# Recurrence kernel: transposes of a and of v with z made from 64 rows at a time, each row half into its own bank

**Profile.** How to read it: one execution, slowest core, us unless ns; L and a number is a source line. 1 busy time by engine, 2 the same in 40 slices (tenths; PEclk the granted TensorE clock), 3 DMA queues, 4 the chain that set the end, 5 groups by cost and what they waited for, 6 DMA issues and landing times.

```text
span 1034.5 us, 29780 instructions
## 1 busy us (share of the span) xinstructions
PE 953.1 (92%) x12330; PEld 803.8 (78%) x12330; DVE 512.3 (50%) x705; ACT 390.0 (38%) x719; POOL 450.6 (44%) x629
## 2 busy tenths in 40 slices
PE   5647999999988888998999999999999999999998
PEld 4536878888876677776888888888888888888887
DVE  7896776677643542895243324332433243234321
ACT  2114555555554554563233323331333133324321
POOL 4585595959587960332133123321332233123311
PEclk9886999999998999999999999999999999999999
DMA  6764667675645541561000100010001000100000
GB/s 103 117 115 69 137 104 146 104 142 100 135 85 114 113 83 29 170 182 39 1 27 1 31 1 26 0 30 0 25 0 30 0 25 0 30 0 26 1 0 26
DMA packets 242915, 61.27 MB, mean 59 GB/s; under 512 B 223728, under 2 KB 238832, under 8 KB 242800
## 3 DMA queue, kind: packets, MB, share of 16 engines
q1 hardware_dynamic: 147760, 44.86, 19.5%
q10 hardware_dynamic: 95040, 14.76, 8.8%
HBM read 44.89 MB, written 14.68 MB: 58 GB/s over the span
## 4 chain that ended last, share of the span: by engine, by line
PE 60%; SPq 17%; DVE 6%; issue 6%; POOL 4%; DMA 3%; ACT 2%; ACTq 2%; DVEq 0%; POOLq 0%
PE ring L1225 22%; PE acc L1225 17%; PE ring L1235 8%; SPq L266 8%; PE acc L1291 4%; PE ring L1267 3%; SPq L349 3%; SPq L304 2%; SPq L363 2%; POOL sysX L455 2%; ACTq L269 2%; POOL prod L451 1%; PE single L488 1%; PE pair L685 1%; DVE xsum L934 1%
## 5 line engine op out<-in xcount | busy, mean ns | idle before, releaser
L1413 POOL TENSOR_TENSOR hid_lo<-sq,hid_hi 128x512 fp32r<-128x512 f32 x132 | 173.9, 1318 | 444.3 <-ACT hid_hi L1352 444.3
L451 POOL TENSOR_TENSOR prod<-sysX 128x220 f32<-128x220 f32 (+14 forms) x191 | 98.2, 514 | 70.2 <-DMA sysX<-systems 51.1
L1464 DVE TENSOR_SCALAR clip<-ring 128x512 f32<-128x512 f32 x96 | 66.1, 689 | 116.8 <-PE ring L1235 113.9
L455 POOL TENSOR_TENSOR sysX<-sysX,prod 128x220 f32<-128x220 f32 (+14 forms) x191 | 111.9, 586 | 15.0
L1352 ACT CAST hid_hi<-sq 128x512 fp32r<-128x512 f32 x132 | 82.0, 621 | 95.4 <-DVE sq L1470 73.6
L1376 ACT ACTIVATE sq<-clip 128x512 f32<-128x512 f32 x96 | 60.7, 632 | 131.5 <-DVE clip L1464 129.7
L1470 DVE SCALAR_TENSOR_TENSOR sq<-clip,sq 128x512 f32<-128x512 f32 x96 | 70.7, 736 | 60.1 <-ACT sq L1376 60.1
L1495 DVE TENSOR_TENSOR sq<-ring,clip 128x512 f32<-128x512 f32 x36 | 24.9, 692 | 120.3 <-PE ring L1235 98.0
L1225 PE MATMUL acc<-hid_hi,wout_hi 128*128 128x512 f32 x192 | 75.9, 395 | 4.8 <-POOL hid_lo L1413 4.5
L1398 ACT COPY clip<-ring 128x512 f32<-128x512 f32 x36 | 21.2, 589 | 153.6 <-PE ring L1235 153.6
L1225 PE MATMUL ring<-x_hi,win_hi 128*128 128x512 f32 x192 | 75.0, 390 | 0.8 <-DVE settled L1567 0.8
(11 more groups left out here) (167 smaller groups left out, 2162.1 us busy)
## 6 DMA issues: line engine op xcount, KB each, us to landing
nat_r<-in_r_dram SPq DMA_DIRECT2D x96, 40.0 KB, 2.9
nat_k<-in_k_dram ACTq DMA_DIRECT2D x48, 80.0 KB, 3.1
vz<-in_v_dram SPq DMA_DIRECT2D x96, 40.0 KB
xT<-yT SPq DMA_DIRECT2D x96, 40.0 KB
out_dram<-res SPq DMA_DIRECT2D x24, 160.0 KB, 1.8
inverses_T<-sysX SPq DMA_DIRECT2D x7, 512.0 KB, 4.2
nat_w<-in_w_dram ACTq DMA_DIRECT2D x44, 80.0 KB
nat_a<-in_a_dram ACTq DMA_DIRECT2D x44, 80.0 KB, 3.3
```

What stands on the lines that cost most here:

```text
L451: g_.tensor_tensor(some, X[:, 0:j, j:j + 1].to_broadcast([P, j, rest]), X[:, j:j + 1, j + 1:BLK].to_broadcast([P, j, rest]), ALU.mult)\
L455: g_.tensor_tensor(X[:, 0:j, j + 1:BLK], X[:, 0:j, j + 1:BLK], some, ALU.add)\
L1413: nc.gpsimd.tensor_tensor(hid[at % HB][1][:, :], sq[at % 2][:, :], f32(hid[at % HB][0][:, :]), ALU.subtract)\
L1464: nc.vector.tensor_scalar(clip[f % 2][:, :], ring[(f + 2) % 4][:, :], -1.0, None, ALU.max).then_inc(clipped, 1)
```

**Starting point.**

- median of 3 runs: 1037.09 us (1036.91 to 1039.21)
- span of the profiled execution (its own records): 1034.5 us
- busy over the span: TensorE / weight loads: 953.1 us (92%) / 803.8 us (78%)
- busy over the span: VectorE / ScalarE / GpSimd: 512.3 / 390.0 / 450.6 us

**Computes.**

```python
for t in range(S):                                   # one 40x40 state per batch and head
    y[:, :, t] = einsum('bhd,bhde->bhe', rt, state)
    Sa = einsum('bhde,bhe->bhd', state, at)
    state = state * wt[:, :, None, :] - einsum('bhd,bhe->bhde', Sa, bt)
    state = state + einsum('bhd,bhe->bhde', vt, kt)
x = y.transpose(0, 2, 1, 3).reshape(3072, 320)
h = x @ w_in                                         # 320 x 2048
x = where(h >= 1, h, where(h <= -1, 0, (h + 1)**2 / 4)) @ w_out
out = maximum(maximum(x @ w1, x @ w2), x @ w3) @ w_last   # 768 wide
```

**Modification.** The transposes of a (`a_`, so far the general `from_input`) and of v with z (`vz_`) take one row half at a time. One transpose of 128 rows into one bank becomes two of 64 rows, the first half into bank 0 and the second into bank 1 of the same tile, as the transposes of k (`k_`) have it already. The evictions read the new layout; what they write, and how many elements, stays. The order of the work stays too.

```diff
+        def by_half(ps):
+            return ps[:, :, 0:HP * CH].rearrange("r j (p t) -> r p j t", p=HP)
...
+            def a_(g):
+                need(loaded["a"][g % NATS["a"]], loads_of("a", g))
+                ps = begin("a", g)
+                x = padded_nat["a"][g % NATS["a"]]
+                for p in range(HP):
+                    for j in range(2):
+                        last = nc.tensor.transpose(ps[:, j, p * CH:(p + 1) * CH],
+                                                   x[rows(j), p, :, :].rearrange("t s e -> t (s e)"),
+                                                   ident[rows(j), rows(j)])
+                last.then_inc(done["a"], 1)
...
                 for j in range(2):
                     for m in range(HP):
                         s, q = divmod(m, 2)
-                        src = vz[g % NATS["v"]][:, 0, j, s, 2 * q:2 * q + 2, :]
-                        last = nc.tensor.transpose(ps[:, j, m * P:(m + 1) * P], src.rearrange("t i e -> t (i e)"),
-                                                   ident[:, :])
+                        at = (j * HP + m) * CH
+                        for half in range(2):
+                            src = vz[g % NATS["v"]][rows(half), 0, j, s, 2 * q:2 * q + 2, :]
+                            last = nc.tensor.transpose(ps[:, half, at:at + CH], src.rearrange("t i e -> t (i e)"),
+                                                       ident[rows(half), rows(half)])
...
-            program("PE", {"w": from_input("w"), "a": from_input("a"), "r": from_input("r"),
+            program("PE", {"w": from_input("w"), "a": a_, "r": from_input("r"),
...
-                nc.scalar.copy(vzT[:, :, :, :], bank_of["vz"][:, :, :].rearrange("r j (m t) -> r j m t", m=HP))\
+                nc.scalar.copy(vzT[:, :, :, :].rearrange("r j m (i t) -> r i (j m) t", i=2),
+                               bank_of["vz"][:, :, :].rearrange("r i (n t) -> r i n t", t=CH))\
                     .then_inc(out["vz"], 1)
...
-                nc.vector.tensor_tensor(aT[g % EARLY][:, :, :, :], by_time(bank_of["a"]),
+                nc.vector.tensor_tensor(aT[g % EARLY][:, :, :, :], by_half(bank_of["a"]),
                                         decay(g)[:, :, :, 0:CH], ALU.mult).then_inc(out["a"], 1)
```

**After the run.** New time over old: 1.0038, so close to no change.

| | before | changed |
|---|---|---|
| median | 1038.51 us (20 runs, 1031.95 to 1042.3) | 1041.94 us (20 runs, 1036.27 to 1045.6) |
| ratio to before | | 1.0038, 95% interval 1.0024 to 1.0052 |
| span of the profiled execution | 1034.5 us | 1041.0 us |

The change makes the kernel slower by 0.38%: little, but clear of the noise. The predicted 1032 us was wrong in its sign, and the measured time lies outside the predicted range. In the profiled pair the distance is 6.5 us, about twice that of the medians (3.4 us), so the tables from one profile each overstate it.

What follows compares the result with a forecast made beforehand. TensorE was taken to bound the recurrence, the first 400 us. 6.0 us saved on v and z plus about 1 us on a made 7 us, less 2 us for waits: about 1032 us, range 1027 to 1038.5.

Steps and rivals of the forecast that it cites:

- TensorE sets the pace: In the recurrence, the first 400 us: once the start is over TensorE bounds it, busy 93.9 of 100 us.
- 0.25 us less per group for v and z: Transposes of v and z: sixteen halves take 0.78 us against 1.03 us, 6.0 us less over 24 groups.
- About 1 us for a: Transposes of a, ahead of z's matmuls: 0.39 instead of 0.5 to 0.6 us, mostly waited away; about 1 us gained.
- I take off 2 us for waits: In the recurrence: fixed engine order makes an earlier TensorE wait longer on others, such as GpSimd; 2 us of gain lost.
- Strongest way to the other side: In the recurrence: shorter work opens one or two more half-clock gaps, 4 to 5 us each, giving 1041 us; slower: chance 0.13.

**Why the prediction was wrong.**

**The main cause.** The time of this recurrence did not follow TensorE's work. The change took up to 11.0 us of it away, nearly all of it at the transposes of v and z and those of k ahead of them, and TensorE lost up to 17.6 us to standing idle (5.7 us more) and to half clock (up to 11.9 us more) in the profiled pair. That the work is not what counts was tested by adding some: with 15.3 us of useless transposes in the changed kernel it took 1040.2 us, not more than the 1041.94 us without them.

Over many runs the same is seen: without the clock loss the mean time fell from 1009.1 us (34 runs of the kernel before) to 1000.7 us (20 runs), 8.4 us; the clock loss, (1 - mean clock) x time, rose from 29.9 to 41.5 us, 11.6 us. The difference of these two, 3.2 us, is the slowdown, by the way the two are made; and the 34 runs are from other rounds than the 20. Part of the clock loss lies in the first 103 us (18.8 us before, 23.9 us changed, in the profiled pair) and cost nothing there, as the first group ended at 103.4 and at 103.6 us. So over the runs the share of the clock is smaller than 11.6 us. If the start differed over all runs as it did in the two profiles (5.1 us), the clock loss behind it rose by 6.5 us, and work and idle time together fell by 3.3 us; this is an estimate. How work and idle time divide over all runs is open, since only one execution of each kernel has a trace.

What turned "no gain" into a loss was the part with a. With v and z alone by halves the kernel took 1038.91 us, ratio to before 0.9986 (0.9957 to 1.0014); with a by halves too it took 1041.94 us, ratio 1.0038 (1.0024 to 1.0052). In the profiles of the two TensorE's work and idle time are equal within 0.1 us, and the 3.5 us between them are matched by 3.4 us more clock loss. This is the nearest that the runs come to the price of the clock alone. Why a brings it is open.

**Point by point.**

- "TensorE sets the pace" (93.9 of 100 us busy): not borne out. It was read from a busy share, by the rule that an engine that is nearly always busy bounds a stage. Work added to it changed nothing over the runs: with 16.6 us more of it, from matmuls of rr that write 128 rows at once, the kernel before took 1039.23 us, ratio 0.9993 (0.9976 to 1.001). A stage whose bound is one engine would have shown most of those 16.6 us (the one profiled execution grew by 5.4 us). The short waits and the clock take up what TensorE's work leaves.
- "0.25 us less per group for v and z": mis-sized, in the favourable direction. The transposes of v and z took 0.59 instead of 1.03 us, 0.44 us less. Twice the 0.39 us of k's eight half transposes was too high a price: those took 0.39 us with a job of 128 rows behind them and take 0.30 us now, with one of 64 rows behind them, and sixteen take twice that. With k the group saves 0.53 us. All in all the work fell by up to 11.0 us (8 to 10 us if half clock is priced by the jobs it slowed) where 7 were forecast.
- "About 1 us for a, since a wait stands behind it": there was no gain, and the reason was another. The transposes of a became 0.11 us shorter (0.50 to 0.39), those of w right behind them 0.11 us longer (0.56 to 0.67). The wait for invT, which was to take up the saving, did not grow: 6.6 us before, 6.7 us with a alone by halves, 6.4 us with the whole change. With a alone 1040.71 us was measured, ratio 1.0019 (0.9995 to 1.0042).
- "I take off 2 us for waits": this is the step that failed, together with the clock, which the sum put at nothing. In place of 2 us the profiled pair shows up to 17.6 us: 5.7 us more idle time and up to 11.9 us more clock loss. The idle time is not made of the waits that were forecast, on GpSimd and other engines: the gaps in which TensorE waited for no engine rose by 5.7 us (7.5 to 13.3 us). Waits for VectorE's rates rose by 1.1 us, and the job that waits for ScalarE's rT or VectorE's inv lost 4.0 us where it had lost 4.5.
- "Strongest way to the other side: one or two more stretches at half clock, each costing 4 to 5 us, 1041 us": right in kind and not in its parts. There were six more of them, and six of the eight were only 3.4 us long, so that each of these cost 1.7 us at most, and the saving that they ate was larger than forecast; that 1041.94 us lies so near to 1041 is luck. This way had a chance of 0.13. The kernel before had shown two such stretches in groups 1 to 23, each behind idle time, and its TensorE was already full of short waits. That was a reason for more.

**What the gaps are.** In the trace the gaps called "issue" end 1.3 to 1.7 us behind the end of a packet of 16 KB in a queue of the kind "instruction", all 19 of them in the changed kernel (the one of 2.00 us at 112.83 us ended 1.42 us behind it). Such packets come every 4.5 us there, so by chance about one gap in ten would end there. So TensorE was, by all signs, waiting for its code. The Trainium skill, page "Runtime: NRT & Kernel Launch", section "Instruction fetch mechanics", says that each engine refills its instruction memory in blocks of 16 KiB or 256 instructions through its own DMA queue, and that the crossing is "mostly hidden". The size agrees with the trace (86 packets, 1.41 MB before), but 7.5 us before and 13.3 us after were not hidden. In the changed kernel with 64 instructions fewer per group, from matmuls of rr that write 128 rows at once, the gaps fell to 3.8 us. The number of instructions alone does not set them, though: with a alone by halves there are 8 more per group than before, and the gaps were 5.8 us in 7. Yet the kernel with 3.8 us of them took 1042.37 us, ratio 1.0036 (1.0009 to 1.0064): the gaps are one source of idle time, not the cause of the loss.

**What the clock does.** The granted clock is either full (2.4 GHz) or half (1.2 GHz), and in groups 1 to 23 of the changed kernel it fell where TensorE stood or had stood idle: behind gaps of 2.00 us (code) and 2.02 us (rates), in one of 3.12 us (rT), and at 181 us behind one of only 0.95 us. Other gaps of 1.30 to 1.62 us had no half clock behind them, so the length of one gap alone does not decide it. The Trainium skill, page "TensorE: Matmul & The Clock Gate", section "What's actually happening", says that a hardware monitor gates the clock by how busy TensorE has been; the trace agrees, with all eight stretches in or within 1.5 us behind a gap of 0.9 us or more. Work put back supports it: with 15.3 us of useless transposes in the changed kernel the clock loss of groups 1 to 23 fell from 18.8 to 10.2 us in the profiles, and that of whole runs from 41.5 to 30.3 us. A direct attempt to gain by it failed: transposes that nobody reads, in the waits ahead of z of the last ten groups, cut the clock loss over the runs by 6.3 us, but added 4.9 us of other time; the ratio to before was 1.0037 (1.0011 to 1.0062), that of the change itself 1.0038 (1.0024 to 1.0052). So that the clock costs time by itself, apart from the idle time that makes it fall, rests on the rows in which the same jobs take 1.06 to 1.13 instead of 0.69 us and on the pair of kernels with and without a by halves, and not on an experiment that took away only the clock.

**What to carry to other kernels.**

Before a saving on an engine that is "94% busy" is counted in full, ask what fills the other 6%: if these are many short waits in a fixed order, the saving can join them, and the question is what the granted clock does then. On TensorE read (1 - clock) x length beside the idle time for each stage; here the two together took more than the whole saving. Price a changed job together with its neighbours: one of them gave 0.09 us more, another took all of its 0.11 us back. Test the claim that an engine sets the pace by adding work to it: if nothing gets slower, taking work away will bring little.

**What the runs showed of the hardware.**

- Sixteen transposes of 64 rows into two banks ran in 0.59 us, 37 ns each, against 129 ns for one of 128 rows. Two of 64 rows do the work of one of 128, so this is 1.7 times as fast.
- The form of the neighbour counts: the same eight transposes of 64 rows took 0.39 us with transposes of 128 rows behind them and 0.30 us with transposes of 64 rows behind them; the same four of w, of 128 rows, took 0.56 us behind transposes of 128 rows and 0.67 us behind ones of 64 rows.
- Fewer matmuls were slower. In float32, 64 records with 64x64 weights took 1.09 us; the same products as 32 records with 64x128 weights took 1.93 us, 1.8 times as long.
- The granted clock fell behind an idle gap as short as 0.95 us, 0.5 us after TensorE had begun to work again, and did not fall behind others of up to 1.62 us. At half clock whole jobs took 1.6 to 1.9 times as long.
- TensorE stopped in the middle of a run of equal matmuls for up to 2.00 us, 1.3 to 1.7 us behind a packet of instructions in every case.
